# Gate sums on token columns, a spread first unit and nine filler products at the start of an attention kernel

**Profiler page.** One profiled execution on the slowest core, in us unless ns is written; L12 is line 12 of the kernel. 1 busy time (PEld: TensorE's weight loads), 2 busy tenths in 40 slices (PEclk: granted clock), 3 DMA queues, 4 the chain that ended last, 5 costly groups with the idle time before them and its releaser, 6 DMA issues.

```text
span 279.6 us, 5217 instructions
## 1 busy us (share of the span) xinstructions
PE 259.5 (93%) x1974; PEld 241.3 (86%) x1974; DVE 171.4 (61%) x398; ACT 115.6 (41%) x214; POOL 81.5 (29%) x99
## 2 busy tenths in 40 slices
PE   0479899998999999999999999999999999999995
PEld 0469778677799999999999987899999999999884
DVE  7897978486867656635874204637663068653572
ACT  2644746487735353463413224321222332232531
POOL 4334588722956343461004000000040000040400
PEclk9959999999999999999999999999999999999998
DMA  6599998976683402100000010000000100000012
GB/s 214 162 279 332 298 258 216 311 239 185 182 246 98 143 3 81 58 19 2 0 0 2 24 49 0 0 0 2 0 2 0 70 2 1 0 2 0 25 47 73
DMA packets 26001, 25.37 MB, mean 91 GB/s; under 512 B 13944, under 2 KB 21720, under 8 KB 25976
## 3 DMA queue, kind: packets, MB, share of 16 engines
q1 hardware_dynamic: 21688, 18.39, 22.9%
q10 hardware_dynamic: 4288, 6.64, 7.2%
HBM read 23.01 MB, written 2.02 MB: 90 GB/s over the span
## 4 chain that ended last, share of the span: by engine, by line
PE 78%; ACT 5%; issue 5%; POOL 3%; DVE 2%; ACTq 0%; POOLq 0%; DVEq 0%
PE shared L1176 31%; PE h_ps L1326 23%; PE hv_ps L1195 3%; PE hv_ps L1199 3%; PE h_ps L1260 2%; PE s_ps L1260 2%; PE s_ps L1225 2%; PE shared L1287 2%; PE shared L1247 1%; POOL qs L602 1%; PE s_ps L1215 1%; PE shared L1340 1%; PE shared L1447 1%; PE shared L1237 1%; PE shared L1272 1%
## 5 line engine op out<-in xcount | busy, mean ns | idle before, releaser
L1109 DVE SCALAR_TENSOR_TENSOR h_lo<-shared,h_hi 128x384 fp32r<-128x384 f32 x48 | 26.6, 557 | 39.3 <-ACT h_hi L823 39.1
L1326 PE MATMUL h_ps<-ch_hi,h_hi 128*128 128x320 f32 x144 | 45.4, 315 | 0.0
L823 ACT ACTIVATE h_hi<-shared 128x384 fp32r<-128x384 f32 x48 | 23.3, 488 | 52.5 <-PE shared L1176 49.4
L1326 PE MATMUL h_ps<-ch_hi,h_lo 128*128 128x320 f32 x144 | 44.5, 309 | 0.0
L1326 PE MATMUL h_ps<-ch_lo,h_hi 128*128 128x320 f32 x144 | 44.3, 308 | 0.0
L1176 PE MATMUL shared<-u_hi,ch_hi 128*128 128x384 f32 x96 | 33.0, 344 | 1.1 <-DVE h_lo L1109 0.6
L1176 PE MATMUL shared<-u_lo,ch_hi 128*128 128x384 f32 x96 | 32.5, 339 | 0.0
L1176 PE MATMUL shared<-u_hi,ch_lo 128*128 128x384 f32 x96 | 32.4, 338 | 0.0
L1044 DVE SCALAR_TENSOR_TENSOR gate<-x,conv_sb,gate 128x384 f32<-128x384 f32 x44 | 27.5, 635 | 2.2 <-ACT gate L847 1.2
L1326 PEld LDWEIGHTS h_ps<-ch_hi,h_hi 128*128 128x128 f32 x144 | 27.1, 188 | 0.4 <-issue 0.2
L1326 PEld LDWEIGHTS h_ps<-ch_lo,h_hi 128*128 128x128 f32 x144 | 27.1, 188 | 0.0
(11 more groups left out here) (184 smaller groups left out, 542.0 us busy)
## 6 DMA issues: line engine op xcount, KB each, us to landing
G_all<-G_scratch SPq DMA_DIRECT2D x11, 512.0 KB, 5.6
o_sig<-on ACTq DMA_DIRECT2D x2, 960.0 KB, 6.3
k_in<-kT SPq DMA_DIRECT2D x24, 80.0 KB
q_in<-qT SPq DMA_DIRECT2D x24, 80.0 KB
v_in<-vn SPq DMA_DIRECT2D x12, 160.0 KB, 5.2
stage<-ch ACTq DMA_DIRECT2D x3, 640.0 KB, 5.8
out<-o_sb SPq DMA_DIRECT2D x12, 160.0 KB, 1.8
kn_in<-kn SPq DMA_DIRECT2D x10, 160.0 KB, 4.8
```

The lines of the kernel that those rows point to most:

```text
L823: act.activation(h_hi[i % 3][:], ps_of(key)[:, 0:T], ACT.Relu).then_inc(hi_ready, 1)
L1109: took(dve.scalar_tensor_tensor(out=h_lo[i % 3][:], in0=ps_of(key)[:, 0:T], scalar=0.0, in1=h_hi[i % 3][:].bitcast(F32), op0=ALU.max, op1= ...
L1326: last = pe.matmul(h2_ps[t][:, 0:DM], a[:, tile_cols(t)], w[:, f, :], start=(f == 0 and n == 0), stop=(f == FT - 1 and n == 2))
```

**Old kernel.**

| | us |
|---|---|
| median of 3 runs | 282.68 |
| lowest and highest | 281.88, 282.94 |
| span of the profiled execution | 279.6 |
| TensorE busy | 259.5 (93%) |
| VectorE busy | 171.4 (61%) |
| ScalarE busy | 115.6 (41%) |
| GpSimd busy | 81.5 (29%) |

**Computes.**

```python
def _attn_ref(q, k, v, i_gate, f_gate, o_gate):
    B, H, S, D = q.shape                       # 2, 8, 768, 40
    ...
    for t in range(S):
        m_new = np.maximum(f_gate[:, :, t] + m, i_gate[:, :, t])
        f_stab = np.exp(f_gate[:, :, t] + m - m_new)
        i_stab = np.exp(i_gate[:, :, t] - m_new)
        m = m_new
        C = f_stab[:, :, None, None] * C + i_stab[:, :, None, None] * np.einsum('bhd,bhe->bhde', vt, kt)
        n = f_stab[:, :, None] * n + i_stab[:, :, None] * kt
        h_tilde = np.einsum('bhde,bhe->bhd', C, qt)
        denom = np.maximum(np.abs(np.einsum('bhd,bhd->bh', n, qt)[:, :, None]), 1.0)
        y[:, :, t] = sigmoid(o_gate[:, :, t]) * h_tilde / denom
    return y

def _moe_ref(x, w_tok1, w_tok2, w_ch1, w_ch2):  # token width 256, channel width 1536
    h = np.maximum(x.transpose(0, 2, 1) @ w_tok1, 0.0) @ w_tok2
    u = x + h.transpose(0, 2, 1)
    return u + np.maximum(u @ w_ch1, 0.0) @ w_ch2

def _moe2_ref(x, w_val, conv_w, w_out):         # x: 2 x 768 x 320
    ...                                         # gate_pre: causal convolution over 5 tokens
    return (sigmoid(gate_pre) * (x @ w_val)) @ w_out
```

**Modification.** The running maximum is made by one scan over all 768 tokens on 16 rows. TensorE turns the maxima (m and m one token back) to token columns, 128 partitions by 96 columns (six chunks by 16 rows); the gates come from DRAM a second time in that form. VectorE makes g and i - m there. TensorE then makes the sums of g by three products: with a triangle of ones (G on columns), the same turned (G on rows, for the save), and with a full tile of ones (the sum over the whole chunk, for W). For the first unit TensorE spreads G to all partitions in PSUM by eight products, where the kernel before reads it back from DRAM. The DRAM copy of G has a row of 128 numbers per head and chunk, so each unit reads eight rows of 512 bytes for each partition where it read one row of 4,096 bytes. The inputs of the second unit are issued ahead of the save of G. ScalarE does a sigmoid of one column at its start, and nine products of a tile of ones stand first in TensorE's program; no other instruction reads their output.

```diff
-    jobs = [("rows", 0)]
+    jobs = [("turned",), ("sums",)]
...
-        G_dram = nc.dram_tensor("G_scratch", [NU, H * L], F32, kind="Internal").ap()
+        G_dram = nc.dram_tensor("G_scratch", [GC, L], F32, kind="Internal").ap()
...
             def G_chunk(u):
                 k = u % 2
-                if u >= 2:
+                if u >= 3:
 
                     sp.wait_ge(expo_ready, 2 * (u - 1))
                     if with_state(u - 2) > 0:
                         sp.wait_ge(decay_ready, with_state(u - 2))
-                sp.dma_start(G_all[k][:], G_dram[u:u + 1, :].broadcast_to([P, H * L])).then_inc(G_in[k], 16)
+                at = (u % NC) * B * H + (u // NC) * H
+                sp.dma_start(G_all[k][:].rearrange("p (h l) -> p h l", l=L),
+                             G_dram[at:at + H, :].unsqueeze(0).broadcast_to([P, H, L])).then_inc(G_in[k], 16)
...
             def chunk(u):
-                G_chunk(u)
+                if u > 2:
+                    G_chunk(u)
                 k_chunk(u)
                 q_chunk(u)
                 if u % NC < NC - 1:
@@ -465,27 +483,24 @@
                 v_chunk(u)
 
             sp.dma_start(f_row[:], fg).then_inc(gates_in, 16)
-            sp.dma_start(ident_in[:], ident).then_inc(ident_loaded, 16)
-            sp.wait_ge(zeroed, 4)
+            sp.dma_start(gates_sb[:], gates).then_inc(gates_col_in, 16)
+            sp.dma_start(masks_sb[:], masks).then_inc(const_in, 16)
+            sp.wait_ge(zeroed_first, 2)
             k_chunk(0)
             q_chunk(0)
-            sp.dma_start(mask_sb[:], mask).then_inc(const_in, 16)
             sp.wait_ge(pool_init, 3)
             kn_chunk(0)
             v_chunk(0)
-            sp.wait_ge(G_saved[0], 16)
-            half = slice(0, HG * L), slice(HG * L, H * L)
-            sp.dma_start(G_all[0][:, half[0]], G_dram[0:1, half[0]].broadcast_to([P, HG * L])).then_inc(G_first, 16)
-            sp.dma_start(G_all[0][:, half[1]], G_dram[0:1, half[1]].broadcast_to([P, HG * L])).then_inc(G_in[0], 16)
-            sp.wait_ge(G_ready, 2)
-            G_save(sp, 0, 1, NC, G_saved[1])
-            G_save(sp, 1, 0, NC, G_saved[1])
+            sp.wait_ge(zeroed, 2)
             k_chunk(1)
             q_chunk(1)
-            sp.wait_ge(G_saved[1], 32)
-            G_chunk(1)
             kn_chunk(1)
             v_chunk(1)
+            sp.wait_ge(G_rows_ready, 1)
+            sp.dma_start(G_dram[:, :], G_rows[:]).then_inc(G_saved, 16)
+            sp.wait_ge(G_saved, 16)
+            G_chunk(1)
+            G_chunk(2)
...
-            pool.memset(g_row[:, 0:1], 0.0).then_inc(rows_init, 1)
-            pool.memset(reset[:], 1.0).then_inc(pool_step, 1)
-            pool.wait_ge(pool_step, 1)
-
-            pool.memset(reset[:].rearrange("r (c l) -> r c l", l=L)[:, :, 0:1], 0.0).then_inc(rows_init, 1)
+            pool.memset(spark[:], 0.0).then_inc(spark_ready, 1)
+            pool.memset(ones[:], 1.0).then_inc(rows_init, 1)
+            pool.memset(m_row[:, 0:1], 0.0).then_inc(rows_init, 1)
...
             act.dma_start(i_row[:], ig).then_inc(gates_in, 16)
+            act.dma_start(ident_in[:], ident).then_inc(ident_loaded, 16)
             act.dma_start(o_sig[:], on[0].rearrange("(c p) d -> p c d", p=P)).then_inc(o_in, 16)
+            act.wait_ge(spark_ready, 1)
+            act.activation(spark[:], spark[:], ACT.Sigmoid)
             act.wait_ge(ident_loaded, 16)
             act.activation(ident_r[:], ident_in[:], ACT.Copy).then_inc(ident_ready, 1)
-            act.wait_ge(G_ready, 1)
-            G_save(act, 0, 0, 1, G_saved[0])
             act.wait_ge(const_in, 16)
-            act.activation(mask_ps, mask_sb[:], ACT.Copy).then_inc(mask_ready, 1)
+            act.activation(mask_ps, mask_sb, ACT.Copy).then_inc(mask_ready, 1)
             output_gate(0)
-            columns(0)
+            act.wait_ge(W_ready, 1)
+            act.activation(w_col[:], W_col[:], ACT.Exp).then_inc(cols_ready, 1)
             exps(0)
...
-            dve.memset(k_in[0][:], 0.0).then_inc(zeroed, 1)
-            dve.memset(q_in[0][:], 0.0).then_inc(zeroed, 1)
+            dve.memset(k_in[0][:], 0.0).then_inc(zeroed_first, 1)
+            dve.memset(q_in[0][:], 0.0).then_inc(zeroed_first, 1)
 
             dve.memset(hv_ps[32:64, :], 0.0)
 
             dve.wait_ge(gates_in, 32)
-            dve.wait_ge(rows_init, 2)
-            for k, (c0, c1) in enumerate(ROWS_PARTS):
-                cols = slice(c0 * L, c1 * L)
-                later = slice(max(cols.start, 1), cols.stop)
-                before = slice(later.start - 1, later.stop - 1)
-                dve.tensor_tensor_scan(m_row[:, cols], f_row[:, cols], i_row[:, cols],
-                                       m_row[:, cols.start - 1:cols.start] if k else NEG,
-                                       ALU.add, ALU.max).then_inc(m_ready, 1)
-                dve.wait_ge(m_ready, k + 1)
-                settle(dve.tensor_tensor(g_row[:, later], f_row[:, later], m_row[:, before], ALU.add))
-                settle(dve.tensor_tensor(g_row[:, later], g_row[:, later], m_row[:, later], ALU.subtract))
-                dve.tensor_tensor_scan(G_row[:, cols], reset[:, cols], g_row[:, cols], 0.0,
-                                       ALU.mult, ALU.add).then_inc(G_ready, 1)
-                dve.wait_ge(G_ready, k + 1)
-                dve.wait_ge(a_ready, k + 1)
-                settle(dve.tensor_tensor(A_row[:, cols], A_row[:, cols], G_row[:, cols], ALU.subtract))
-
-                def by_chunk(row):
-                    return row[:, cols].rearrange("r (c l) -> r c l", l=L)
-
-                dve.tensor_tensor(by_chunk(W_row), by_chunk(A_row),
-                                  by_chunk(G_row)[:, :, L - 1:L].broadcast_to([B * H, c1 - c0, L]),
-                                  ALU.add).then_inc(rows_ready, 1)
-
-            def columns(k):
-                c0, c1 = ROWS_PARTS[k]
-                dve.wait_ge(cols_ready, k + 1)
-                took(dve.tensor_copy(A_col[:, c0 * B * H:c1 * B * H],
-                                     ps_of(("rows", k))[:, c0 * B * H:c1 * B * H]), ("rows", k))
-                done(dve, ("rows", k))
-
-            columns(0)
+            dve.tensor_tensor_scan(m_row[:, 1:1 + S], f_row[:], i_row[:], NEG, ALU.add, ALU.max).then_inc(m_ready, 1)
+
+            dve.wait_ge(gates_col_in, 16)
+            full(dve, ("turned",))
+            m_ps = ps_of(("turned",))
+            settle(dve.tensor_tensor(g_col[:], gates_sb[:, 0:GC], m_ps[:, GC:2 * GC], ALU.add))
+            dve.tensor_tensor(g_col[:], g_col[:], m_ps[:, 0:GC], ALU.subtract).then_inc(g_ready, 1)
+            step = after(dve.tensor_tensor(im_col[:], gates_sb[:, GC:2 * GC], m_ps[:, 0:GC], ALU.subtract))
+            dve.wait_ge(vector_step, step)
+            dve.sem_inc(shared_done[J[("turned",)] % 2], 1)
+
+            full(dve, ("sums",))
+            took(dve.tensor_tensor(A_col[:], im_col[:], ps_of(("sums",))[:, 0:GC], ALU.subtract), ("sums",))
+            dve.wait_ge(sums_ready, 1)
+            dve.tensor_copy(G_rows[:], s_ps[1][0:GC, GC:GC + L]).then_inc(G_rows_ready, 1)
+            done(dve, ("sums",))
+            dve.tensor_tensor(W_col[:], A_col[:], s_ps[1][:, 0:GC], ALU.add).then_inc(W_ready, 1)
+
             dve.wait_ge(const_in, 16)
-            dve.wait_ge(mask_ready, 1)
...
+                if u == 1:
+                    dve.wait_ge(mask_ready, 1)
                 for g in groups:
-                    if u == 0 and g == 0:
-                        dve.wait_ge(G_first, 16)
+                    if u == 0:
+                        dve.wait_ge(spread_full, g + 1)
                     else:
-                        dve.wait_ge(G_in[u % 2], 16 * (u // 2 + 1))
+                        dve.wait_ge(G_in[u % 2], G_times(u))
                     for j in range(HG):
                         h = g * HG + j
                         col = n * B * H + b * H + h
+                        G = spread_ps[g][:, tile_cols(j)] if u == 0 else G_all[u % 2][:, tile_cols(h)]
                         last = dve.scalar_tensor_tensor(
-                            out=prob[(2 * u + g) % 4][:, tile_cols(j)], in0=G_all[u % 2][:, tile_cols(h)],
-                            scalar=A_col[:, col:col + 1], in1=mask_ps, op0=ALU.add, op1=ALU.min)
+                            out=prob[(2 * u + g) % 4][:, tile_cols(j)], in0=G,
+                            scalar=A_col[:, col:col + 1], in1=mask_sb if u == 0 else mask_ps,
+                            op0=ALU.add, op1=ALU.min)
                     last.then_inc(expo_ready, 1)
...
                             if w >= 2:
                                 pe.wait_ge(prob_ready, w - 1)
+                            elif w == 1:
+                                pe.wait_ge(G_rows_ready, 1)
+                                pe.wait_ge(W_ready, 1)
                             for j in range(HG):
...
+            def gate_columns():
+
+                ps = begin(("turned",))
```

(123 more changed lines are left out.)

9 lines of the change are left out of this document (removed).

**Predicted.** The prediction took the first 20 us to be bound by a chain of waits. It summed 3.0 us gained at the start, plus 0.3 for earlier inputs, less 0.7 for packets, to 2.6 us: 280.1 us, between 277.6 and 283.0.

**Outcome.** The kernel now needs 0.58% less time.

| | before | changed |
|---|---|---|
| median of 11 runs, us | 282.50 | 280.62 |
| lowest and highest, us | 281.71, 283.03 | 279.78, 282.13 |
| span of the profiled execution, us | 279.6 | 280.3 |
| ratio of the times, 95% interval | | 0.9942 (0.9925 to 0.9959) |

The change makes the kernel 0.58% faster: 1.6 us by the ratio, 1.9 us by the medians. The profiled execution of the changed kernel took 282.13 us, the longest of its 11 runs, so its span alone would say the opposite. The other ten have spans of 278.0 to 279.1 us. What follows takes mechanisms from the profiles and the size of an effect from the times.

What follows compares the result with a forecast made beforehand.

Steps and rivals of the forecast that it cites:

- The save 2.1 us earlier starts the second unit's decay 2.5 us earlier: At the start, a shorter gate stage sends G's save out 2.1 us earlier; the decay awaiting its copy starts about 2.5 earlier.
- The first probabilities gain about 3 us: First unit: exponents gain over 4 us, but score products stand behind sums and spread on TensorE, leaving probabilities about 3 us.
- The second unit's earlier inputs, put at 0.3 us: Second unit's loads no longer queue behind the save of G; credited with 0.3 us in the sum.
- 1,024 packets of 512 bytes for each unit, charged at 0.7 us: G's copies in smaller pieces take at most 3.0 us of 16 engines against some 1.5; 0.7 us charged over saturated units.
- The DMA engines have room before 14 us but none at 28 to 34: DMA load in the kernel before: share 0.59 before 14 us, 1.07 at 28 to 34 us.
- The fillers cost nothing: Nine filler products at TensorE's start were to end before the scan does, put at 5.1 us, at no cost.
- The way to the other side: Small packets cost 1.2 us in each of four saturated units, clock falls longer: 284.3 us; slower had a chance of 0.11.

**Why the prediction was right, and where its terms were off.**

The kernel became 1.6 to 1.9 us faster (280.62 us, ratio 0.9942, interval 0.9925 to 0.9959); forecast were 280.1 us and 2.6 us less than before. The direction and about two thirds of the size were right. Several terms behind the sum were not.

**Main cause, as far as the runs show it.** There is less to load. From about 20 to 36 us this kernel is limited by its DMA engines (share of 1.03 to 1.11 in windows of both kernels, 311 to 329 GB/s), and the change takes 0.36 MB away from them: TensorE spreads the first unit's G, so the copy of 0.52 MB from DRAM is gone, and new tiles of 0.16 MB are added. That traffic costs was shown by adding it back: with one more copy of 0.52 MB, queued behind the copy that the second unit needs and read by nobody, the kernel took 282.45 us, 1.0007 of the kernel before (0.9977 to 1.0037) where the changed kernel takes 0.9942. That is 1.8 us more and all of the gain. In proportion, 0.36 MB is worth 1.2 us. This is an estimate from that run, whose copy runs from 15 us on; the copy that the change removes was issued at 9.2 us, where the engines had room (shares of 0.35 to 0.63 from 8 to 14 us), and may have cost less.

The second cause is the order of the loads, the second unit's inputs ahead of the save. In the kernel before, with these inputs (0.66 MB) issued early and nothing else changed, the time was 280.95 us instead of 282.01 (ratio 0.9964, interval 0.9942 to 0.9985), 1.0 us less. By what it gains stays open: in that profile the second unit's decay came 0.95 us later (18.96 for 18.01) and no more bytes were moved in the first 24 us (230 GB/s for 229). The two together would be 2.2 us; 1.6 to 1.9 was measured. How they share it can't be told more closely with these intervals.

**The save 2.1 us earlier starts the second unit's decay 2.5 us earlier.** This step failed. The save did go out 2.0 us earlier (9.32 for 11.35), but took 5.2 us from issue to the copy that waits for it instead of 2.15 (11.35 to 13.50); the decay started at 18.71 in the profile, against 18.01. Holding the save back to 11.33 us changed nothing (281.17 us, ratio 0.9946), nor did issuing it at 8.1 us ahead of the second unit's inputs (281.21 us, ratio 0.9952). The packet records split the 5.2 us. The first packet starts 2.2 us behind the issue, with 640 KB of inputs ahead in the queue, where it took 0.8 us with the save at 11.33. Then 90 of the save's 96 packets start within 0.7 us and the last six only 1.7 us later. The queue alone is not the cause of this second part: with the save held back to 14.45 us, with the DMA engines 4% busy from 12 to 14 us and 1% from 16 to 18, the last six packets were again 1.2 us behind the other 90, and the save took 3.4 us. The Trainium skill ("DMA: Bandwidth & Descriptors", Why a DMA increments its semaphore by 16 and not by 1) says that the engines which carry one DMA finish independently and that only the full count means that all has landed. This case fits: six packets are one sixteenth of the 96, and the copies of G waited for them while the DMA engines were 6% busy. Why these six start late isn't shown.

**The first probabilities gain about 3 us.** Right in size, wrong in worth. The first products with the scores start at 13.37 us instead of 16.18 (the lines of the kernel before are below), but VectorE then waits 3.18 us for the second unit's copy, and the second unit's exponents start at 18.78 us, in the kernel before at 18.77. In these profiles none of the 3 us is passed on. Without the fillers the spread ended 3.0 us later (12.50 for 9.52) and the first products started 0.6 us later (14.01), at no cost: 280.73 us (ratio 0.9943). But an early first unit may be worth something: with the first unit's G read from DRAM again, which starts the first exponents at 18.07 us and brings the copy back, the kernel took 3.4 us more, of which the copy's traffic may be some 1.8, going by the run with one more copy.

```profile
16.18 1.47 DVE L947 TENSOR_TENSOR prob<-s_ps,prob 128x512 f32<-128x512 f32 x2
...
18.77 2.15 DVE L935 SCALAR_TENSOR_TENSOR prob<-G_all,A_col,h_ps 128x128 f32<-128x128 f32 x8
```

**The second unit's earlier inputs, put at 0.3 us.** Too small: alone, in the kernel before, they brought 1.0 us.

**1,024 packets of 512 bytes for each unit, charged at 0.7 us.** This term doesn't exist. The eight rows of a unit lie one behind the other in DRAM, and the records show 1,408 packets of 4,096 bytes before and after. The total of the main queue fell from 21,688 packets to 21,408. The term should have been a credit for the first unit's copy that is no longer made. That the forecast came so near the result (280.1 for 280.62 us) is in part luck: 3.0 us for the start, 0.3 for the inputs and 0.7 off for the packets stood where some 1.2 us for the bytes and 1.0 for the order belonged.

**The DMA engines have room before 14 us but none at 28 to 34.** Read rightly (shares of 0.59 and 1.07), and this was the limit that mattered; but the sum then followed the chain of waits of the first two units, and used the saturated stretch only for a correction. With the first token weight (768 KB) issued into the idle stretch behind the save, the share of 12 to 15 us rose from 0.06 to 0.85 and the fourth unit no longer waited for its copy; the kernel took 280.03 us (ratio 0.9910, interval 0.9873 to 0.9946). This points the same way, but the interval overlaps that of the changed kernel (0.9925 to 0.9959), and the times of that kernel also go with the granted clock (277.65 to 279.03 us at 0.998 to 1.00, 281.82 and 282.98 at 0.982).

**The fillers cost nothing.** Right: they end at 5.13 us and the transposes start at 5.17, right behind the scan (5.02). They are not needed either: without them the time was the same, and in the profile with the first token weight early the spread took 3.67 us with the fillers in place, in the shortest span of all (276.4 us).

**The way to the other side**, small packets and a longer stretch at a low clock to 284.3 us, didn't come about: there are no small packets, and of the 11 runs those with a mean granted clock of 1.00 (280.32 and 280.32 us) and those with 0.985 to 0.988 (279.78 to 280.90 us) take the same time; the slowest, 282.13 us, had 0.994.

**What to carry to other kernels.**

When the DMA engines saturate for a stretch behind the start, count bytes before chains: here 0.52 MB that nobody read cost 1.8 us, and a save issued at 8.1, 9.3 or 11.3 us made no difference (at 14.45 us it cost 2.5). A small save that others wait for can be slow for two reasons, the queue ahead of it and its own last packets, and an earlier issue did not shorten this kernel. Independent loads put behind it, ahead of the wait, fill the hole; that this shortens the kernel is likely here (0.9 us by the ratio), but not shown. And ask of every broadcast through DRAM that an idle TensorE could make instead what its bytes cost in the full stretch, not only what its latency costs. Last, don't measure a change of 0.6% by a pair of profiles: here the two spans said 0.7 us slower and the runs 1.6 us faster.

**What the runs showed of the hardware.**

- A DMA of 48 KB from SBUF to DRAM took 5.2 us from issue to landing right behind 640 KB of inputs (issued at 9.32), and 1.5 us (issued at 11.33) or 3.4 us (issued at 14.45) with nothing right ahead of it. So an idle queue does not by itself make it fast: at 11.33 all 96 packets start within 0.3 us, at 14.45 the last six start 1.2 us behind the rest. The issue itself took 1.62 us in the first case and 0.32 and 0.33 us in the others.
- Rows that are contiguous in DRAM were merged: a source of eight rows of 512 bytes, broadcast to 128 partitions, moved as 4,096 byte packets.
- TensorE ran at the low one of its two levels at the start although the windows print a granted clock of 1.00 there. The trace's first clock entry begins only at 4.9 us, and the windows print 1.00 for what lies ahead of it. The 18 records of the nine fillers took 0.228 us each, and the 16 records of the score products, of the same shape, 0.128 us each from 10.58 us on. With the fillers the spread's 16 records took 0.124 us each, and without them 0.229. So the engine had been at the level of 1.2 GHz until the fillers had run, and was at that of 2.4 GHz behind them. The Trainium skill ("TensorE: Matmul & The Clock Gate", What's actually happening) states that the throttled level is the default and that activity releases it. The durations agree, and the granted clock printed for the first microseconds does not; here the measured durations decide.
- The same holds for the kernel before: its first score products, at 8.81 us, took 0.218 us a record under a printed 1.00, and its first clock entry begins at 11.8 us. The mean clock of an execution leaves this start out too.
- Nine fillers don't always bring the high level. In two of the six profiles that have both fillers and spread, the spread was slow: 2.88 us with the save at 14.45, and 3.67 us with the first token weight early.

```profile
8.81 3.48 PE L1215 MATMUL s_ps<-q_in,k_in 128*128 128x128 f32 x16 [2.87 <-DMA q_in<-qT]
```

```profile
8.73 3.67 PE L1379 MATMUL h_ps<-masks_sb,g_col 128*128 128x128 f32 x16
```

The first line is of the kernel before, the second of the kernel with the first token weight early.
